# Search for each expert's threshold with four token columns in one counting matmul, and a separate home for the third w1 piece

## The diff under test

- In the trips the threshold is found with seven digits (2 bits, then five bits six times) in place of five (7, 7, 7, 7 and 4 bits). The comparison's table has 32 columns a token column in place of 128.
- One counting matmul takes four token columns at once: 4 x 32 weight columns against 4 x 8 moving columns, so six matmuls in place of 24. Only the diagonal blocks of the 128x32 result mean something: VectorE multiplies it by a fixed 0/1 mask (`same_t`) into float16, one matmul with a fixed matrix (`merge`) adds the four blocks of rows, and VectorE adds the four groups of columns. So a digit has three exchanges between VectorE and TensorE in place of two; 23 in a trip in place of 12.
- The exchanges get new places, and six (in place of two) of each next search run a trip earlier; for the second expert they run ahead of the first trip, the last three among the transposes of the gathered x.
- The comparison is no longer made in halves at two places; only the listing of the tokens still is.
- w1's third piece has a buffer of its own (`w1_third`) in place of the slot of the first; ScalarE makes its high half at the end of the trip before. GpSimd stores all three row blocks before it splits the fourth piece.

```diff
             hT = [sbuf(f"hT_{n}", [P, 3, CAP], F32R, ctx) for n in ("hi", "lo")]
-            g32 = sbuf("g32", [P, 2, CAP], F32, ctx)
-            neg = sbuf("neg", [P, CAP], F32, ctx)
+            with ExitStack() as dense:
+                g32 = sbuf("g32", [P, 2, CAP], F32, dense)
+                neg = sbuf("neg", [P, CAP], F32, dense)
+            w1_third = [sbuf(f"w1_third_{n}", [P, DC, P], F32R, ctx) for n in ("hi", "lo")]
+            sbuf("rest_of_dense", [P, 3 * CAP - 2 * DC * P], F32, ctx)
             st1 = sbuf("w1_stage", [P, 2, DC, P], F32, ctx)
...
             JN = 2 ** DIGIT
-            LOOP_SHIFTS = [25, 18, 11, 4, 0]
-            LOOP_JNS = [P, P, P, P, 16]
-            assert all(2 ** (a - z) == j for a, z, j in zip([32] + LOOP_SHIFTS, LOOP_SHIFTS, LOOP_JNS))
+            TB = P // JN
+            SHIFTS = [30] + [DIGIT * (DIGITS - d) for d in range(1, DIGITS + 1)]
+            assert TT % TB == 0 and SHIFTS[1] == 25 and SHIFTS[-1] == 0
             best = sbuf("best", [P, TT], F32, ctx)
...
             isbest = sbuf("is_best", [P, TT, NE], BF16, ctx)
-            thrJ = sbuf("digit_thresholds", [P, P], I32, ctx)
-            stepsJ = sbuf("digit_steps", [P, P], I32, ctx)
+            thrJ = sbuf("digit_thresholds", [P, JN], I32, ctx)
+            stepsJ = sbuf("digit_steps", [P, JN], I32, ctx)
+            same_t = sbuf("same_t", [P, TB, NE], F32, ctx)
+            merge = sbuf("merge", [P, JN], F16, ctx)
+            parts = sbuf("partial_counts", [P, TB, NE], F16, ctx)
+            counts = sbuf("whole_counts", [JN, NE], F32, ctx)
+            sbuf("rest_of_tables", [P, 2 * P - 3 * JN - 2 * TB * NE], F32, ctx)
             flags = sbuf("digit_flags", [P, NE], BF16, ctx)
-            late_thr = sbuf("first_thresholds", [P, P], I32, ctx)
+            sbuf("rest_of_thresholds", [P, P - NE], F32, ctx)
             first_thr = sbuf("coarse_thresholds", [P, JN], I32, ctx)
-            late_sign = st2[:, 0, 0:P].bitcast(I32)
+            far_t = g32[:, 1, 0:TB * NE].rearrange("p (t e) -> p t e", e=NE)
+            far_j = g32[:, 1, P:P + JN]
             iota_far = sbuf("iota_far", [P, NE], F32, ctx)
...
             onehot = sbuf("onehot", [P, TT, P], BF16, ctx)
+            digit_onehot = onehot[:, :, :].rearrange("p t j -> p (t j)")[:, 0:TT * JN].rearrange("p (t j) -> p t j", j=JN)
             tk = onehot[:, TT - 2:TT, :].rearrange("p a b -> p (a b)")[:, 0:NE * TT]
...
             LAG = 2
-            LINKS = 50
+
+            def w1_at(n, c):
+                return w1_third[n][:] if c == 2 else w1s[n][:, c % 2]
+
+            LINKS = 65
 
...
 
-            FINAL = 2 * len(LOOP_SHIFTS)
+            FINAL = 3 * len(SHIFTS)
             RI = FINAL + 2
-            NEXT = 2
-            READY = [("h", 23), ("a", 23), ("h", 3), ("a", 2), ("a", 4), ("a", 6), ("h", 10), ("a", 9), ("a", 10), ("h", 14),
-                     ("h", 15), ("h", 17), ("h", 19)]
-            SUMMED = [("a", 22), ("a", 23), ("h", 4), ("h", 5), ("a", 5), ("a", 7), ("h", 11), ("h", 12), ("a", 11), ("a", 12),
-                      ("h", 16), ("a", 16)]
-            HALF = {0: ("h", 22), 2: ("h", 2), 4: ("a", 3), 6: ("h", 8), 8: ("a", 10), 11: ("a", 14)}
+            NEXT = 6
+            READY = [("h", 20), ("h", 21), ("a", 19), ("a", 20), ("a", 22), ("a", 23), ("h", 0), ("h", 2), ("h", 3),
+                     ("h", 4), ("a", 3), ("h", 6), ("a", 4), ("a", 6), ("a", 7), ("h", 8), ("a", 8), ("h", 11),
+                     ("a", 9), ("a", 10), ("a", 11), ("h", 15), ("h", 17), ("h", 19)]
+            SUMMED = [("a", 18), ("h", 21), ("h", 22), ("a", 21), ("a", 22), ("a", 23), ("h", 1), ("a", 0), ("a", 1),
+                      ("h", 5), ("a", 3), ("h", 6), ("a", 5), ("a", 6), ("a", 7), ("h", 10), ("a", 8), ("h", 11),
+                      ("h", 12), ("h", 13), ("h", 14), ("h", 16), ("a", 16)]
+            HALF = {FINAL + 1: ("a", 14)}
             assert len(SUMMED) == RI and len(READY) == RI + 1
...
 
-                pool.iota(stepsJ[:], pattern=[[1, P]], base=0, channel_multiplier=0).then_inc(t_iot, 1)
+                pool.iota(stepsJ[:], pattern=[[1, JN]], base=0, channel_multiplier=0).then_inc(t_iot, 1)
                 pool.iota(edges[:], pattern=[[P, CT + 1]], base=0, channel_multiplier=0, allow_small_or_imprecise_dtypes=True).then_inc(t_iot, 1)
                 pool.iota(iota_far[:], pattern=[[1, NE]], base=100, channel_multiplier=0, allow_small_or_imprecise_dtypes=True).then_inc(t_iot, 1)
+                pool.iota(far_t, pattern=[[-JN, TB], [0, NE]], base=0, channel_multiplier=1, allow_small_or_imprecise_dtypes=True).then_inc(t_iot, 1)
+                pool.iota(far_j, pattern=[[-1, JN]], base=0, channel_multiplier=1, allow_small_or_imprecise_dtypes=True).then_inc(t_iot, 1)
 
...
                     pool.wait_ge(t_w1h, FC * r + c + 1)
-                    pool.tensor_tensor(w1s[1][:, c % 2], st1[:, c % 2], w1s[0][:, c % 2].bitcast(F32), ALU.subtract).then_inc(t_w1, 1)
+                    pool.tensor_tensor(w1_at(1, c), st1[:, c % 2], w1_at(0, c).bitcast(F32), ALU.subtract).then_inc(t_w1, 1)
 
...
                         split_w1(r + 1, 2)
-                        store_rows(r, 0)
+                        for c in (0, 2, 1):
+                            store_rows(r, c)
                         split_w1(r + 1, 3)
-                        store_rows(r, 2)
-                        store_rows(r, 1)
 
...
                     act.wait_ge(t_ld1[c % 2], 16 * (FC // 2 * r + c // 2 + 1))
-                    act.activation(w1s[0][:, c % 2], st1[:, c % 2], ACT.Copy).then_inc(t_w1h, 1)
+                    act.activation(w1_at(0, c), st1[:, c % 2], ACT.Copy).then_inc(t_w1h, 1)
 
...
                 hi_w2(0, 1)
+                hi_w1(0, 2)
                 for c in range(CT):
...
                             act.wait_ge(t_h, SLOTS * r + s + 1)
-                        if what == "h" and s < 2:
-                            hi_w1(r, s + 2)
+                        if (what, s) == ("h", 1):
+                            hi_w1(r, 3)
                         if what == "h" and s < FC:
...
                             hi_x(r + 1, TRANSPOSE[what, s])
+                    if not last:
+                        act.wait_ge(t_gr, 2 + GC * (r + 1))
+                        hi_w1(r + 1, 2)
                     act.wait_ge(t_free, r + 1)
...
 
+                def digit_at_least(thrs):
+                    return dve.tensor_tensor(digit_onehot, best[:].rearrange("p (t a) -> p t a", a=1).broadcast_to((P, TT, JN)),
+                                             thrs[:, 0:JN].bitcast(F32).rearrange("p (a j) -> p a j", a=1).broadcast_to((P, TT, JN)), ALU.is_ge)
+
                 def flagged(n, counts):
...
                     if n == 1:
-                        l(dve.tensor_scalar(late_thr[:], stepsJ[:], LOOP_SHIFTS[0], -2 ** 31, ALU.logical_shift_left, ALU.bitwise_xor))
+                        dve.wait_ge(t_iot, 10)
+                        l(dve.tensor_scalar(same_t[:], far_t, 0.0, None, ALU.is_ge))
                     elif n == 2:
-                        l(dve.tensor_scalar(late_sign, late_thr[:], 31, 0x7fffffff, ALU.arith_shift_right, ALU.bitwise_and))
+                        l(dve.scalar_tensor_tensor(same_t[:], far_t, float(JN), same_t[:], ALU.is_lt, ALU.mult))
                     elif n == 3:
-                        l(dve.tensor_tensor(late_thr[:], late_thr[:], late_sign, ALU.bitwise_xor))
-                    elif n == 4:
-                        l(dve.memset(late_thr[:, 0:1], 0x7f7fffff))
+                        l(dve.tensor_scalar(merge[:], far_j, 0.0, None, ALU.is_equal))
+                    elif 3 < n < 3 + TB:
+                        l(dve.scalar_tensor_tensor(merge[:], far_j, float((n - 3) * JN), merge[:], ALU.is_equal, ALU.max))
 
...
 
-                    d = k // 2
-                    if k in HALF:
-                        pass
-                    elif k >= 1:
+                    if k >= 1 and k not in HALF:
                         dve.wait_ge(t_out, RI * (r - 1) + k)
-                    if k < FINAL and k % 2 == 0:
-                        at_least(TT // 2, TT, thrJ if d else late_thr, LOOP_JNS[d]).then_inc(t_in, 1)
+                    d = k // 3
+                    if k == 0:
+                        best_values(l)
+                        digit_at_least(first_thr).then_inc(t_in, 1)
+                    elif k < FINAL and k % 3 == 0:
+                        l(dve.tensor_reduce(sm[:, 0, 0:1], psR[:, 96:96 + NE], AX.X, ALU.max))
+                        if d == 1:
+                            first_key(l, SHIFTS[0])
+                        else:
+                            l(dve.tensor_copy(passed_i[:], sm[:, 0, 0:1]))
+                            l(dve.tensor_scalar(key[:], passed_i[:], SHIFTS[d - 1], key[:, 0:1], ALU.logical_shift_left, ALU.bitwise_xor))
+                        j0 = 0 if d == DIGITS else 1
```

(64 more changed lines are left out.)

## The program it belongs to

```python
x = attention(q, k, v)                       # local window of 96 keys and 8 global keys, 4 x 8 heads
logits = x @ w_gate                          # N = 3072 tokens, E = 8 experts, cap = 384
order = np.argsort(-logits.flatten())
for idx in order:                            # greedy: best pairs first, at most cap tokens to an expert
    tok, e = idx // E, idx % E
    if assigned[tok] >= 0 or counts[e] >= cap: continue
    assigned[tok] = e; counts[e] += 1
for e in range(E):
    mask = assigned == e
    y[mask] = np.maximum(x[mask] @ w1[e], 0.0) @ w2[e]        # 512 -> 1024 -> 512
h = y @ w_in                                                  # 512 -> 2048
out = (np.maximum(h, 0.0) + alpha * np.minimum(h, 0.0)) @ w_out   # 2048 -> 512
```

## The kernel as it stood

| what | value |
| --- | --- |
| median of 3 runs | 1116.32 us (1115.12 to 1117.23) |
| the profiled execution | 1115.24 us |
| its span | 1113.5 us, granted clock 0.979 |
| TensorE busy, span share | 1071.3 us, 96% (weight loads 963.7 us, 87%) |
| VectorE, ScalarE, GpSimd busy | 604.6, 465.4, 451.7 us |
| counting matmuls in the trips (L1327) | 864, of 8 columns, 166 ns median each |
| flag sums in the trips (L1330) | 36, 181 ns median |
| comparisons (L1113) | 68 instructions, 111.2 us busy, mean 1651 ns |
| TensorE's recorded waits from 250 to 1110 us | for GpSimd's low half of w1 1.3 us in 7 times, for the comparison 0.6 us in 3 |
| length of a trip | 108.1 us (VectorE's copy of the indices starts at 285.51 and at 393.64 us) |
| first comparison for the second expert, ahead of the trips | starts at 239.62 us, 3.43 us for two halves of 128x1536 |
| a comparison of two halves of 128x384 for the first expert | 1.03 us |
| granted clock, 236 to 240, 240 to 244, 244 to 248, 248 to 252 us | 0.50, 0.84, 0.58, 0.99 |

### One profiled run, no edit

The page is one execution under the profiler, slowest core; times in us unless marked ns, Lnnn a source line. Parts: engine busy times, 40 slices in busy tenths (PEclk is TensorE's granted clock), DMA queues, the critical chain, the costliest instruction groups (busy, mean ns, idle before and its releaser), DMA issues.

```text
span 1113.5 us, 22525 instructions
## 1 busy us (share of the span) xinstructions
PE 1071.3 (96%) x7929; PEld 963.7 (87%) x7929; DVE 604.6 (54%) x1713; ACT 465.4 (42%) x1138; POOL 451.7 (41%) x415
## 2 busy tenths in 40 slices
PE   6999999679999999999999999999999999999997
PEld 5888888569988998898989898989998899889996
DVE  5887877574463646454555456445554555551211
ACT  5877777013334333433343343333433433243332
POOL 3777200036225622562354245424632463156222
PEclk9999999579999999999999999999999999999999
DMA  6788653023011401230222022111301130114000
GB/s 153 210 223 230 168 146 100 12 86 96 1 39 48 122 0 39 73 95 0 60 79 68 2 73 94 38 37 47 102 20 38 47 108 15 38 47 122 2 1 29
DMA packets 132988, 80.98 MB, mean 73 GB/s; under 512 B 83780, under 2 KB 116548, under 8 KB 132932
## 3 DMA queue, kind: packets, MB, share of 16 engines
q1 hardware_dynamic: 126532, 59.29, 19.9%
q0 software_dynamic: 6400, 20.98, 5.8%
HBM read 67.66 MB, written 12.58 MB: 72 GB/s over the span
## 4 chain that ended last, share of the span: by engine, by line
PE 40%; issue 25%; POOL 10%; DVE 4%; ACT 1%; DMA 0%; POOLq 0%; DVEq 0%; ACTq 0%
PE b_bank L1351 13%; PE b_bank L1353 12%; PE b_bank L1352 12%; POOL hT_lo L943 6%; POOL w_lo L908 2%; DVE onehot L1113 2%; POOL w_lo L904 1%; PE b_bank L1327 1%; PE b_bank L1316 1%; PE b_bank L1346 1%; POOL x_gathered L914 1%; DMA x_gathered<-x_rows,idx_next 0%; ACT w_hi L970 0%; DVE onehot L1091 0%; POOLq L942 0%
## 5 line engine op out<-in xcount | busy, mean ns | idle before, releaser
L943 POOL TENSOR_TENSOR hT_lo<-g,hT_hi 128x384 fp32r<-128x384 f32 x128 | 137.6, 1075 | 385.2 <-ACT hT_hi L1007 385.0
L1281 DVE SCALAR_TENSOR_TENSOR g<-neg,minus_slope,g 128x384 f32<-128x384 f32 x128 | 86.1, 673 | 213.9 <-ACT neg L1004 213.0
L1351 PE MATMUL b_bank<-yT_hi,wi_hi 128*128 128x384 f32 x512 | 175.8, 343 | 0.0
L1353 PE MATMUL b_bank<-yT_hi,wi_lo 128*128 128x384 f32 x512 | 172.2, 336 | 0.0
L1352 PE MATMUL b_bank<-yT_lo,wi_hi 128*128 128x384 f32 x512 | 171.6, 335 | 0.0
L1351 PE MATMUL b_bank<-wo_hi,hT_hi 128*128 128x512 f32 x384 | 153.7, 400 | 0.6
L1353 PE MATMUL b_bank<-wo_hi,hT_lo 128*128 128x512 f32 x384 | 151.6, 395 | 0.0
L1352 PE MATMUL b_bank<-wo_lo,hT_hi 128*128 128x512 f32 x384 | 151.2, 394 | 0.0
L1007 ACT ACTIVATE hT_hi<-g 128x384 fp32r<-128x384 f32 x128 | 67.3, 526 | 169.5 <-DVE g L1281 169.5
L1003 ACT ACTIVATE g<-b_bank 128x384 f32<-128x384 f32 x128 | 62.6, 489 | 173.0 <-PE b_bank L1353 161.4
L904 POOL TENSOR_TENSOR w_lo<-w_stage,w_hi 128x512 fp32r<-128x512 f32 x64 | 86.2, 1347 | 77.7 <-ACT w_hi L966 77.2
(11 more groups left out here) (185 smaller groups left out, 2072.6 us busy)
## 6 DMA issues: line engine op xcount, KB each, us to landing
w_stage<-in_moe_w_dram SPq DMA_DIRECT2D x128, 256.0 KB, 3.1
arena<-in_q_dram SPq DMA_DIRECT2D x24, 256.0 KB, 3.2
arena<-in_k_dram SPq DMA_DIRECT2D x24, 256.0 KB, 4.2
arena<-in_v_dram SPq DMA_DIRECT2D x24, 256.0 KB, 3.6
x_rows<-arena SPq DMA_DIRECT2D x24, 256.0 KB, 2.4
stage<-in_moe_w_in_dram POOLq DMA_DIRECT2D x16, 256.0 KB, 4.2
stage<-in_moe_w_out_dram POOLq DMA_DIRECT2D x16, 256.0 KB, 3.9
arena<-in_v_dram SPq DMA_DIRECT2D x16, 32.0 KB, 2.8
```

The lines of the kernel that those rows point to most:

```text
L943: pool.tensor_tensor(hT[1][:, s % 3, :], g32[:, s % 2, :], hT[0][:, s % 3, :].bitcast(F32), ALU.subtract).then_inc(t_gr, 1)
L1281: dve.scalar_tensor_tensor(g32[:, s % 2, :], neg[:], minus_slope[:, g:g + 1], g32[:, s % 2, :], ALU.mult, ALU.add).then_inc(t_ga, 1)
L1351: pe.matmul(dst, stat[0], mov[0], start=first, stop=False)
L1353: return pe.matmul(dst, stat[1], mov[0], start=False, stop=last_)
```

## Expected

The prediction took TensorE to bound the trips. Search savings -5, w1's third piece -3.5, new waiting +1 and a later start +4.5 made -3 us in a span of 1113.5: 1113 us forecast, range 1106 to 1121.

## Timing with the edit

The edit cost 1.2% of the run time.

The changed kernel took 1130.53 us (median of 4 runs, 1128.95 to 1132.3) against 1116.78 us (4 runs, 1115.12 to 1117.99) of the kernel before: a ratio of 1.0125, 95% interval 1.0104 to 1.0145. It is slower by 13.7 us.

The account below looks back on a forecast made before the run.

Parts of the forecast that it names:

- TensorE bounds the trips, and its queue sets the end one for one: In the trips: TensorE's matmuls follow without gaps, so queue changes move the end one for one; VectorE is half idle.
- A group of six counting matmuls costs about 0.26 us: In each trip's threshold search: seven groups of six counting matmuls were put at 7 x 0.26 us.
- seven merges and seven flag sums (14 x 0.13): In each trip's search: 0.13 us per small matmul; with the counting groups 3.6 us, against 4.2 us before.
- The wait of 0.44 us a trip for w1's third piece goes: At w1's third piece in each trip: its own buffer should end a 0.44 us loss, 3.5 us in eight trips.
- the 7.5 us forecast: Over the trips together: they were to become 7.5 us shorter, from terms of -5, -3.5 and +1 us.
- 0.1 to 0.2 us of waiting a trip at VectorE's product with the 0/1 mask: At new exchanges, above all the masked product behind block h10's activation: 0.1 to 0.2 us waiting a trip, 1 us.
- A start of the first trip 4.5 us later: Ahead of the first trip: four more exchanges move its start to 253.3 from 248.9 us, 4.5 us later.

## Review

### Why the prediction was wrong

The forecast was 1113 us, faster; measured were 1130.5 us, slower. The main cause is a price: the 14 small matmuls a trip that merge the partial counts and sum the flags were put at 0.13 us each and cost 0.32 and 0.31 us; padded to the form that has the price of 0.13 us, they gave back 16.3 us.

- **TensorE bounds the trips, and its queue sets the end one for one: right.** TensorE is busy 108.40 of 108.40 us of a trip after. When only its small matmuls got cheaper, the seven stretches between VectorE's copies of the indices, one copy in each of the eight trips, got 16.3 us shorter together and the whole kernel 17.4 us (1130.53 to 1113.15, medians of runs on different chips).
- **A group of six counting matmuls costs about 0.26 us: right.** It takes 0.16 us itself and the matmul behind it 0.09 us more.
- **"seven merges and seven flag sums (14 x 0.13)": the step that failed, and the main cause of the outcome.** The price of 0.13 us was read from a flag sum that uses the whole 128 x 128 array. In the changed kernel the merge has 32 weight columns and the flag sum 32 rows. The merge costs 0.32 us and the flag sum 0.31 us: 0.10 ahead of it, 0.11 itself, 0.11 behind. By the distances that is 4.4 us a trip in place of 1.8. With only these two padded to 128 x 128, a full trip fell from 108.44 to 105.97 us, the seven stretches by 16.3 us, and the kernel to 1113.15 us, 0.9948 of the kernel before (0.9928 to 0.9969). The Trainium skill, page "TensorEngine Tiling (Array Packing)", section "Key Properties", says that changing the tiling mode drains TensorE. By that rule a lone matmul of another form pays at its entry and at its exit, and the trace agrees: against the padded form, 0.10 us more stand ahead of it and 0.07 us more between its start and the next. The runs show that the price belongs to the form; that the drain is what takes the time is not shown. The kernel before already had such matmuls, those of the last digit with 16 columns and 16 flag rows; the prediction did not use them. Its flag sum has 0.33 in place of 0.23 us ahead of it and costs 0.31 us:

```profile
527.57 0.40 PE L1353 MATMUL b_bank<-wo_hi,hT_lo 128*128 128x512 f32 x1
527.90 0.17 PE L1330 MATMUL b_bank<-digit_flags,ones 16*128 16x8 bf16 x1
528.00 0.44 PE L1351 MATMUL b_bank<-yT_hi,wi_hi 128*128 128x384 f32 x1
```

- **The wait of 0.44 us a trip for w1's third piece goes: right.** The piece is there, and between the second and the third piece TensorE has nothing but the counting group. Two more waits that the forecast missed went too. The comparison is shorter now (0.96 in place of 1.75 us) and the exchanges stand at other places; no run tells which of the two ended them. One stood in every full trip, at the first dense block: VectorE was comparing until 504.89, while ScalarE's part of the block had been ready since 503.95. The low part of that block ended at 507.14 and TensorE's first use of it began at 507.19, 0.40 us after a matmul that is worth 0.17; with the restart behind it that is 0.34 us:

```profile
503.13 1.76 DVE L1113 TENSOR_TENSOR onehot<-best,digit_thresholds 128x1536 bf16<-128x1536 f32 x1
504.81 0.61 DVE L1281 SCALAR_TENSOR_TENSOR g<-neg,minus_slope,g 128x384 f32<-128x384 f32 x1
...
506.12 1.02 POOL L943 TENSOR_TENSOR hT_lo<-g,hT_hi 128x384 fp32r<-128x384 f32 x1 [8.22 <-ACT hT_hi L1007]
506.79 0.34 PE L1353 MATMUL b_bank<-yT_hi,wi_lo 128*128 128x384 f32 x1
507.19 0.50 PE L1351 MATMUL b_bank<-wo_hi,hT_hi 128*128 128x512 f32 x1
```

  The other stood in three of the six full trips, 0.35 us ahead of a counting group whose comparison had lasted 5.89 us beside GpSimd's splits; that is 0.18 us a trip. Together with the small matmuls in their padded form (4.7 to 3.7 us a trip by the distances) this makes 1.0 + 0.44 + 0.34 + 0.18 = 2.0 us a trip; measured with the padded forms: 107.96 - 105.97 = 1.99. So but for the form's price the trips gained more than the 7.5 us forecast: 13.5 us.
- **0.1 to 0.2 us of waiting a trip at VectorE's product with the 0/1 mask: not found.** No wait of TensorE was recorded in a trip after, and the distances hold none.
- **A start of the first trip 4.5 us later: mis-sized.** It was 8.6 us, counted from the first expert's list of tokens. The missing 4 us are one VectorE instruction, held 4.50 us while GpSimd split four weight pieces back to back. With GpSimd's splits moved behind the comparison alone it took 0.16 us, the start came 4.2 us earlier, and the kernel took 1126.34 us (1.0063 against 1.0125). The Trainium skill, page "SBUF — State Buffer", section "Who interferes with whom", says that a VectorE instruction with two SBUF inputs contends with a GpSimd instruction that reads SBUF. The trace agrees: the held instruction is of that kind, and the one just before it with one input took 0.15 us beside the same GpSimd work. With the padded forms, though, a one-input instruction was held as well, for 5.21 us, and in the trips of the changed kernel the one that makes the flags took 0.77 us in place of 0.16 beside one GpSimd instruction (306.42 to 307.19 us; GpSimd's ended at 307.16). The same section of the Trainium skill says that `tensor_scalar`, which these two were, can run in a mode that uses the shared ports too; no trace here shows the mode.
- **The clock at the start of the first trip: not in the sum.** The trip began at half clock, and the part from its first matmul to VectorE's copy of the indices is 2.2 us longer than before. It was as long (38.6 us in place of 36.6) where the four further exchanges ahead of the trips were left out, so they do not explain it. Only one trace of the kernel before is there, and its other executions differ: of the 14 beside the runs told here the spans went from 1113.9 us at a mean granted clock of 0.981 to 1120.6 us at 0.973. So part of the 2.2 us may be the luck of this pair of executions, and what decides the clock at that moment stays open.

Added up from the two traces: 8.6 (start) + 2.2 (first trip's beginning) + 2.9 (the seven stretches) = 13.7 us, as the medians differ; the traces differ by another 1.9 us in the part up to the first expert's list. With the two small matmuls padded and GpSimd's splits moved the kernel takes 1109.0 us, 0.9907 of the kernel before (0.9884 to 0.993).

### What to carry to other kernels

A small matmul between large ones is priced by its form as well as by its columns: take the price from a row of the same form, and where it stands alone among 128 x 128 ones, try it with its weights or rows padded with zeros. Read such a price from the distance between starts, one matmul ahead and one behind; the waits show nothing of it. Before a chain of tiny VectorE instructions is put on the critical path, look at what GpSimd does at that time: its whole run of instructions can stand in front of one of them.

### What the runs showed of the hardware

- One merge of 128 x 32 cost 0.32 us and one flag sum of 32 x 128 cost 0.31 us among 128 x 128 matmuls, 0.13 us each when padded to 128 x 128, with the same moving columns and types.
- VectorE was held not for one GpSimd instruction but for four in a row: 4.50 us against four splits of about 1.25 us. In the kernel before, a comparison of 1.75 us lasted 5.89 us beside three splits of 1.3 us in a row. With the padded forms the hold fell on another instruction, a comparison with a constant from one SBUF input of 128 x 8 float32, which began 0.26 us before the first split, while GpSimd issued the gather, and ended with the fourth, after 5.21 us. With GpSimd's splits moved as well it took 0.17 us. An instruction with one input of one element a partition took 0.15 us beside a split (244.97 us of the changed kernel's trace).
